# Two layers on one core: the opening of the second layer paired in two slots, and part of the first tile's up-projections moved to the other half of TensorE's rows

**Profile.** How to read it: one execution, slowest core, us unless ns; L and a number is a source line. 1 busy time by engine, 2 the same in 40 slices (tenths; PEclk the granted TensorE clock), 3 DMA queues, 4 the chain that set the end, 5 groups by cost and what they waited for, 6 DMA issues and landing times.

```text
span 1175.2 us, 25694 instructions
## 1 busy us (share of the span) xinstructions
PE 1167.0 (99%) x9906; PEld 1127.6 (96%) x9906; DVE 962.0 (82%) x1505; ACT 806.2 (69%) x1468; POOL 367.3 (31%) x265
## 2 busy tenths in 40 slices
PE   9999999999999999999999999999999999999998
PEld 7989999999999999999999999999999999999987
DVE  7978898878778787887878878787787878878787
ACT  5877766666667676666766666676666766666676
POOL 4994634070420606125070430705215070000000
PEclk9999999999999999999999999999999999999999
DMA  8511111110111101111111111101111000100001
GB/s 211 138 51 29 37 27 35 25 33 12 23 35 29 35 11 18 35 28 35 17 22 29 25 35 28 35 9 21 35 29 35 13 17 3 26 2 15 1 1 28
DMA packets 113173, 37.32 MB, mean 32 GB/s; under 512 B 101662, under 2 KB 110878, under 8 KB 113052
## 3 DMA queue, kind: packets, MB, share of 16 engines
q1 hardware_dynamic: 111100, 34.87, 14.1%
q10 hardware_dynamic: 1952, 0.80, 0.3%
HBM read 23.84 MB, written 6.29 MB: 26 GB/s over the span
## 4 chain that ended last, share of the span: by engine, by line
PE 94%; POOL 3%; DVE 1%; ACT 1%; issue 1%; SPq 0%; DMA 0%; POOLq 0%; DVEq 0%; ACTq 0%
PE y L608 49%; PE h L608 44%; POOL wd_lo L564 1%; POOL wa_lo L562 1%; POOL wo L568 1%; POOL wo L566 0%; DVE tap L1428 0%; DMA xc<-in_x_dram 0%; POOL gen L548 0%; ACT relu L1142 0%; DVE xd_lo L1533 0%; ACT gen L1131 0%; SPq L392 0%; DVE tap L1435 0%; PE y L674 0%
## 5 line engine op out<-in xcount | busy, mean ns | idle before, releaser
L608 PE MATMUL y<-g_hi,wo 64*128 64x512 f32 x3048 | 693.8, 393 | 0.2
L608 PE MATMUL y<-g_lo,wo 64*128 64x512 f32 x2032 | 514.8, 392 | 0.0
L608 PEld LDWEIGHTS y<-g_hi,wo 64*128 64x128 f32 x3048 | 412.8, 184 | 14.8 <-PE y L608 1.5
L529 POOL TENSOR_TENSOR tap<-xc,gen 128x768 f32<-128x768 f32 x98 | 150.9, 1546 | 575.2 <-DVE xd_lo L1515 555.1
L608 PEld LDWEIGHTS y<-g_lo,wo 64*128 64x128 f32 x2032 | 297.4, 184 | 2.2
L1167 ACT ACTIVATE turns<-turns 128x512 f32<-128x512 f32 x238 | 150.2, 631 | 182.5 <-DVE turns L1466 182.5
L608 PE MATMUL h<-xa_hi,wa_hi 64*128 64x512 f32 x1018 | 266.5, 396 | 0.2 <-issue 0.2
L608 PE MATMUL h<-xa_hi,wa_lo 64*128 64x512 f32 x1018 | 261.9, 391 | 0.0
L608 PE MATMUL h<-xa_lo,wa_hi 64*128 64x512 f32 x1018 | 261.5, 391 | 0.0
L1486 DVE TENSOR_TENSOR h<-h,turns 128x512 f32<-128x512 f32 x238 | 165.6, 696 | 114.7 <-ACT turns L1167 114.2
L1460 DVE SCALAR_TENSOR_TENSOR h<-h,relu 128x512 f32<-128x512 f32 x249 | 173.3, 696 | 55.9 <-ACT relu L1142 53.4
(11 more groups left out here) (125 smaller groups left out, 1075.1 us busy)
## 6 DMA issues: line engine op xcount, KB each, us to landing
xc<-in_x_dram SPq DMA_DIRECT2D x60, 240.0 KB
out_dram<-arena SPq DMA_DIRECT2D x62, 64.0 KB, 1.9
xt_a<-x_blocks SPq DMA_DIRECT2D x224, 16.0 KB, 1.8
arena<-in_moe_w_out_dram SPq DMA_DIRECT2D x16, 192.0 KB, 3.6
arena<-in_moe_w_in_dram SPq DMA_DIRECT2D x16, 128.0 KB, 2.7
out_dram<-arena SPq DMA_DIRECT2D x62, 32.0 KB, 1.7
xt_d<-x_blocks SPq DMA_DIRECT2D x112, 16.0 KB, 1.8
arena<-in_moe_w_in_dram SPq DMA_DIRECT2D x16, 64.0 KB, 3.4
```

What stands on the lines that cost most here:

```text
L529: pool.tensor_tensor(tap[:, k % 2, :].rearrange("p (r g) -> p r g", g=GROUP), rows[k], wk, ALU.mult).then_inc(pool_step, 1)
L608: return pe.matmul(o, w[rows, :], x[rows, :], start=start, stop=stop)
```

**Timings so far.**

| what | before |
|---|---|
| median of three runs | 1176.79 us |
| the profiled execution's own time, its span | 1176.98 us, 1175.2 us |
| PE (matmul) busy | 1167.0 us (99%) |
| PE weight loads busy | 1127.6 us (96%) |
| DVE busy | 962.0 us (82%) |
| ACT busy | 806.2 us (69%) |
| POOL busy | 367.3 us (31%) |
| granted TensorE clock | 1.00 |
| chain that ended last | PE 94%, POOL 3%, DVE 1%, ACT 1%, issue 1% |
| matmuls that started in 40 to 50, 60 to 70, 90 to 100 us | 77, 61, 87 |

**Task.**

```python
def _moe_ref(x, w_in, w_out):          # w_in 192 x 2048, w_out 2048 x 192
    h = np.maximum(x @ w_in, 0.0)
    return (h * h @ w_out).astype(np.float32)

def _moe2_ref(x, w_in, w_out):
    h = x @ w_in
    g = h * np.cos(h)
    return (g @ w_out).astype(np.float32)
```

**Modification.** Five things are changed. (1) In slots 6 to 15 one or two of the three up halves of the last 64 channels go from TOP to BOTTOM; for it SyncE copies the weights' and x's rows to the other partitions. (2) The catch-up after slot 17 is in halves. (3) Slots 19 and 20 become `opening_slot`: both layers' halves interleaved, with x2 wanted near the slot's start. (4) The x2 steps of tile 1 come before `high(17)` and `low(17)`; x2's last 64 channels are summed into PSUM and split from there. (5) The second tile's rows are made two slots earlier and loaded ahead of the next softmax weights, the softmax steps of part 1 stand ahead of slot 0, the Sin table is loaded a slot later, and four weight pieces are split later.

```diff
-        return (SLOTS - 3, SLOTS - 9)[t] if t < PEEL else TURN
+        return (SLOTS - 4, SLOTS - 8)[t] if t < PEEL else TURN
...
+        FIRST_MOVED = 3
-        CONV_SLOTS = (1, 1, 2, 2, 3, 4, 5, 6, 7, 8, 9, 10, 11)
+        CONV_SLOTS = (0, 0, 1, 1, 2, 2, 3, 4, 5, 6, 7, 8, 9)
-        HI_AT = {4: 2, 5: 4, 6: 5, 7: 6, 8: 8, 9: 9, 10: 11, 11: 13, 12: 15, 13: 18, 14: 20, 15: 22}
+        HI_AT = {4: 2, 5: 4, 6: 5, 7: 6, 8: 8, 9: 9, 10: 11, 11: 13, 12: 19, 13: 21, 14: 23, 15: 25}
-        SOFTMAX_AFTER = {0: [(1, 2), (1, 3), (1, 4)]}
-        SOFTMAX_AFTER.update({n: [(n - 1, 0)] for n in range(3, 10)})
+        SOFTMAX_AFTER = {n: [(n - 1, 0)] for n in range(3, 10)}
-        SIN_AFTER = 16
+        SIN_AFTER = 17
+        def moved_down(n):
+            return () if not FIRST_MOVED * PF <= n < SLOTS else (0, 1) if n % 2 else (1,)
+        def y1_d_sum(t):
+            return first_sums(0)[DD:P, 1, :] if t == 1 else y1_part
...
+            def copy_head_weights(pc):
+                cols, odd = slice(pc * PIECE, (pc + 1) * PIECE), slice(pc * PIECE + P, (pc + 1) * PIECE)
+                sp.wait_ge(piece_ready[pc], 2)
+                for w, at in ((wd_lo, cols), (wd_hi, odd)):
+                    sp.dma_start(w[DD:P, at].bitcast(F32), w[0:DD, at].bitcast(F32)).then_inc(head_w_copied[pc], 16)
...
+            load_rows(1)
             load_gen(sp, 1)
-            load_rows(1)
+            sp.wait_ge(x1_hi_ready, 2)
+            sp.dma_start(xd_hi[DD:P, 0, :].bitcast(F32), xd_hi[0:DD, 0, :].bitcast(F32)).then_inc(head_x_copied, 16)
...
-                if m <= 0:
+                if m in range(D2):
+                    opening_slot(n, m, par, of, o1, o2, f1, f2, down1)
+                    return
+                if m < 0:
                     head_slot(t, i, par, o1, down1)
                     if n == CATCH_UP:
-                        pe.wait_ge(g1_ready, k + 1)
-                        pe.wait_ge(y1_d_done, k)
-                        pe.wait_ge(down1_done, k)
-                        down_alone(*down_at(k)).then_inc(down1_done, 1)
-                    if m == 0:
-                        pe.wait_ge(x2_split, 1)
-                        up_alone(o2, 1, f2, of).then_inc(up2_done, 1)
+                        catch_down(n - D1)
...
+            def opening_slot(n, m, par, of, o1, o2, f1, f2, down):
+                k = down_of_slot(n)
+                pe.wait_ge(g1_ready, before_in_bank(n) + 1)
+                if m % PF == 0:
+                    pe.wait_ge(piece_ready[PL + m // PF], 2)
+                up_a(o1, 0, f1, par, TOP, 0, start=True)
+                pe.wait_ge(x2_hi_ready, 1)
+                up_a(o2, 1, f2, of, BOTTOM, 0, start=True)
+                up_a(o1, 0, f1, par, TOP, 1)
+                up_a(o2, 1, f2, of, BOTTOM, 2)
+                up_a(o1, 0, f1, par, TOP, 2)
+                pe.wait_ge(y1_read, 1)
+                up_a(o2, 1, f2, of, BOTTOM, 1)
+                up_d(o1, 0, f1, par, 0)
+                pe.wait_ge(x2_split, 1)
+                up_d(o2, 1, f2, of, 0)
...
+                up_a(o1, 0, f1, par, BOTTOM, 2, stop=True).then_inc(up1_done, 1)
...
             def head_slot(t, i, par, o, down):
...
                 for k in range(3):
                     last = down_a(down, BOTTOM, k, start=k == 0)
-                    last_up = up_d(o, 0, i, par, k)
+                    if k < len(kept):
+                        last_up = up_d(o, 0, i, par, kept[k])
...
+                for k in moved:
+                    last_up = up_d_bottom(o, i, k, stop=k == moved[-1])
+                last_up.then_inc(up1_done, 1)
...
 # ScalarE, slot
+                if i == Y1_AT and t == 1:
+                    x2_part(t, par)
+                    x2_high_a(t, par)
+                    x2_high_d(t, par)
                 if live(n) and m != 0:
                     high(n)
...
 # VectorE, slot
+                if i == Y1_AT and t == 1:
+                    sum_y1(t)
+                    x2_low_a(t, par)
+                    x2_low_d(t, par)
                 if live(n) and m != 0:
                     low(n)
```

More of the change, by code:

```diff
@@ L241, in conv_ffn_ffn_kernel @@
         w_copied = sem("w_copied")
+        head_w_copied = [sem(f"head_w_copied{pc}") for pc in range(PL)]
+        head_x_copied = sem("head_x_copied")
         y1_summed = sem("y1_summed")
@@ L299, in down_of_slot @@
             return n - HEAD_D1 if n <= CATCH_UP else n - D1
+        def moved_down(n):
+            return () if not FIRST_MOVED * PF <= n < SLOTS else (0, 1) if n % 2 else (1,)
         def downs_in_halves(n):
-            return n + 1 - (n > CATCH_UP - D1)
+            return n + 1
         def parts(m):
@@ L483, in _ @@
                 load_piece(pc)
+                if FIRST_MOVED <= pc - RING + 1 < PL:
+                    copy_head_weights(pc - RING + 1)
             load_rows(2)
@@ L620, in up_d, with up_d_bottom @@
                 return half(o[:, cols], w[:, f * P:(f + 1) * P], x[:, par, cols], l, **group)
+            def up_d_bottom(o, f, k, **group):
+                w = wd_lo if k == 1 else wd_hi
+                return half(o, w[:, f * P:(f + 1) * P], xd_hi[:, 0, :], BOTTOM, **group)
             def up_d_top(o, f, cols=slice(0, TOK), **group):
@@ L652, in up_alone @@
                 return up_d(o, l, f, par, 2, stop=True)
[L654 to L664, removed]
             def last_down(k, y, l, f, hi, lo):
@@ L796, in last_tail_up @@
                 down_d(down, TOP, 0)
-                pe.wait_ge(h2_left, m)
+                pe.wait_ge(h2_left, m + 1)
                 up_a(o, 1, f, of, TOP, 0, cols)
@@ L806, in last_tail_up @@
                 down_a(down, BOTTOM, 2)
-                pe.wait_ge(h2_left, m + 1)
+                pe.wait_ge(h2_left, m + 2)
                 up_a(o2, 1, f, of, TOP, 0, cols2)
@@ L947, in slot @@
                     return
-                if m <= 0:
+                if m in range(D2):
+                    opening_slot(n, m, par, of, o1, o2, f1, f2, down1)
+                    return
+                if m < 0:
                     head_slot(t, i, par, o1, down1)
                     if n == CATCH_UP:
-                        k = n - D1
-                        pe.wait_ge(g1_ready, k + 1)
-                        pe.wait_ge(y1_d_done, k)
-                        pe.wait_ge(down1_done, k)
-                        down_alone(*down_at(k)).then_inc(down1_done, 1)
-                    if m == 0:
-                        pe.wait_ge(x2_split, 1)
-                        up_alone(o2, 1, f2, of).then_inc(up2_done, 1)
+                        catch_down(n - D1)
                     return
@@ L996, in d_first @@
                         if m == D2:
-                            pe.wait_ge(y1_summed, 1)
-                            pe.wait_ge(y1_read, 1)
+                            pe.wait_ge(x2_split, 1)
                         y2_free(t, i, y2_d_ready)
@@ L1051, in slot, with catch_down @@
                 a_last()
+            def catch_down(k):
+                down = down_at(k)
+                pe.wait_ge(g1_ready, k + 1)
+                pe.wait_ge(y1_d_done, k)
+                down_d(down, TOP, 0)
+                pe.wait_ge(down1_done, k)
+                down_a(down, BOTTOM, 0)
+                down_d(down, TOP, 1).then_inc(y1_d_left, 1)
+                down_a(down, BOTTOM, 1)
+                down_a(down, BOTTOM, 2).then_inc(y1_a_left, 1)
+                pe.wait_ge(y1_d_left, downs_in_halves(k))
+                down_d(down, BOTTOM, 0)
+                pe.wait_ge(y1_a_left, downs_in_halves(k))
+                down_a(down, TOP, 0)
+                down_d(down, BOTTOM, 1, stop=True).then_inc(y1_d_done, 1)
+                down_a(down, TOP, 1)
+                down_a(down, TOP, 2, stop=True).then_inc(down1_done, 1)
@@ new lines, in opening_slot @@
+            def opening_slot(n, m, par, of, o1, o2, f1, f2, down):
[12 more added lines that the diff above has]
+                up_d(o1, 0, f1, par, 0)
+                pe.wait_ge(x2_split, 1)
+                up_d(o2, 1, f2, of, 0)
+                up_d(o1, 0, f1, par, 1)
+                up_d(o2, 1, f2, of, 1)
+                up_d(o1, 0, f1, par, 2).then_inc(h1_left, 1)
+                up_d(o2, 1, f2, of, 2).then_inc(h2_left, 1)
+                pe.wait_ge(h2_left, m + 1)
+                up_a(o2, 1, f2, of, TOP, 0)
+                pe.wait_ge(g1_ready, k + 1)
+                pe.wait_ge(down1_done, k)
+                down_a(down, BOTTOM, 0, start=True)
+                up_a(o2, 1, f2, of, TOP, 1)
+                down_a(down, BOTTOM, 1)
+                up_a(o2, 1, f2, of, TOP, 2, stop=True).then_inc(up2_done, 1)
+                down_a(down, BOTTOM, 2).then_inc(y1_a_left, 1)
+                pe.wait_ge(y1_d_done, k)
+                down_d(down, TOP, 0, start=True)
+                pe.wait_ge(h1_left, n - HEAD_D1 + 1)
+                up_a(o1, 0, f1, par, BOTTOM, 0)
+                down_d(down, TOP, 1).then_inc(y1_d_left, 1)
```

(34 more changed lines are left out.)

**Forecast.** The prediction took TensorE to set the head's pace, at 2.57 us a slot. Moved halves gain 2.6 us, VectorE's added operations lose 0.5 and the opening 0.2: about 1.9 us faster, 1174.8 us, range 1172.6 to 1177.0.

**After the run.** The kernel needs nearly the same time, 0.41% more.

| what | before | after |
|---|---|---|
| median | 1176.79 us (5 runs) | 1182.01 us (5 runs, 1181.14 to 1182.13) |
| ratio, 95% interval | | 1.0041 (1.0030 to 1.0052) |
| the profiled execution, its span | 1176.98, 1175.2 us | 1182.01, 1180.2 us |
| PE busy | 1167.0 us | 1166.9 us |

A forecast was written before the change was run, and what follows sets the result against it.

The forecast's parts named there:

- The step that failed: Scope of the change: it touches only the first 76 us; from slot 21 on the work is the same.
- the sum: Whole kernel: 2.6 us gained by moved halves, less 0.5 and 0.2 us lost, about 1.9 us faster.
- strongest way to the slower side: Head: VectorE falls behind shorter slots and the x2 split runs long, eating all and 1 us more, 1178 us; no separate chance.
- Halves moved to the other side: Slots 6 to 15: 10 halves on the fuller side, not 11; 2.3 to 3.5 us saved, 2.6 taken.
- VectorE's earlier operations: Slots 0 to 2: two row operations after each delay chunk 2's low part about 1.3 us; slot 5 loses 0.5 us.
- The opening: Slots 19 to 21: 0.6 us saved before slot 21, but slot 19 starts about 0.8 us later; 0.2 us lost.
- slot 21 is held by layer 2's chunk 0: Slot 21 waits for that chunk's low part, 5.5 us after slot 19's relu begins, so 8.5 us after slot 19.

**Why it was slower, and what the prediction had wrong.**

**The main cause** is one number of the change that has nothing to do with the head. A slot is one step of the loop, 4.4 us long once both layers run, and each tile's rows of x are turned (transposed in blocks) on VectorE and moved by copies a few slots before they are used. Tile 2's rows are turned in slot 24 in place of slot 23. The 24 copies behind the turn are issued by SyncE at 0.6 to 0.7 us each, 16.7 us in all, and ScalarE takes their result in slot 28. Started at 96.5 us they kept ScalarE waiting 2.00 us from 112.5 us on, with layer 2's Sin in its queue behind them, and TensorE then stood 2.40 us. With only this number put back, the changed kernel took 1178.98 us and not 1182.01; with only this number changed in the kernel before, that one took 1180.72 us and not 1176.9; and with the weight pieces split early in both, the turn made 1180.77 us out of 1178.05. So it is worth 2.7 to 3.8 us of the 5.2.

**The step that failed** was the sentence that the change touches only the first 76 us and that from slot 21 on the work is the same. The work was the same, but two of its dates were not. The diff's first hunk moves the turn, which the list of the five changes doesn't name, and the table of the weight pieces moves the splitting of four pieces from slots 15 to 22 into slots 19 to 25 and the two behind each; both act between slots 24 and 32. The second cost 0.9 us: with the turn put back and the pieces early again the kernel took 1178.05 us, against 1178.98, and ScalarE's relus no longer fell behind by 1.1 us between slots 24 and 28. Together the two dates are 4.0 us (1182.01 against 1178.05), more than half of the 7.1 us between the 1.9 us gained in the sum and the 5.2 us lost, and no term of the sum stood for them. The prediction's strongest way to the slower side was a VectorE that falls behind the shorter slots, and a long split of x2, layer 2's input. The profile shows neither as the main loss: the shorter slots 6 to 15 took 2.2 to 2.4 us each (2.9 us with tile 1's turn in it), and the one wait behind the x2 split, ahead of slot 19, was 0.57 us. (The sum itself, 1176.79 less 1.9, is 1174.9 and not 1174.8.)

**Halves moved to the other side, forecast 2.6 us: right.** In the changed kernel slot 6 started at 33.27 and slot 17 at 59.45 us, 26.18 us apart; before, it was 30.49 and 59.35, or 28.86 apart: 2.7 us. From the timelines of PE, after and before:

```profile
33.27 0.39 PE L629 MATMUL h<-xa_hi,wa_hi 64*128 64x512 f32 x1
```

```profile
30.49 0.47 PE L608 MATMUL h<-xa_hi,wa_hi 64*128 64x512 f32 x1
```

With the halves left where they had been (the turn and the pieces put back) the kernel took 1180.51 us, against 1178.05 with them moved: 2.5 us. These medians may hold executions that differ in VectorE's wait told below. Where two profiled executions had the same short wait, the halves brought 1.9 us up to slot 21.

**VectorE's earlier operations, forecast 0.5 us lost: the sign right, the size not.** The forecast was that two row operations after each of slots 0 to 2 bring the low part of chunk 2 1.3 us late, and slot 5 waits for it. The loss was 2.3 us by the relus (0.28 at slot 2, 2.61 at slot 5) and 2.5 by the start of slot 6, in three waits of TensorE for low parts, 0.37, 1.34 and 0.23 us long. The prediction counted the row operations and passed over the softmax steps that now stand ahead of slot 0. One of them, a `tensor_scalar` on 32 elements a partition, took 0.22 us in the kernel before and 2.02 us here, while GpSimd was splitting weights. The low part of chunk 0 behind it started 2.1 us later than before (22.69 against 20.62), and that of chunk 2, with the row operations in between, 3.6 us later (29.85 against 26.29):

```profile
18.94 2.02 DVE L1405 TENSOR_SCALAR stat<-stat 128x32 f32<-128x32 f32 x1
...
22.69 0.69 DVE L1592 TENSOR_TENSOR g_lo<-h,g_hi 128x512 fp32r<-128x512 f32 x1
...
26.65 0.69 DVE L1592 TENSOR_TENSOR g_lo<-h,g_hi 128x512 fp32r<-128x512 f32 x1
```

In the timeline of PE slot 4 starts as soon as the last of these is through, at 27.60 us:

```profile
27.60 0.47 PE L629 MATMUL h<-xa_hi,wa_hi 64*128 64x512 f32 x1 [1.34 <-DVE g_lo L1592]
```

In an execution where that same `tensor_scalar` took 1.01 us (the changed kernel with only the weight pieces early again), the low part of chunk 2 came 1.4 us later than before (27.70 us) and slot 5's relu 0.46 us late and not 2.6. These are the forecast's 1.3 and 0.5, but in part by luck: 0.8 us of the 1.4 stood already at the low part of chunk 0 (21.38 against 20.62 us), ahead of the row operations. The term that was missing is the `tensor_scalar`. Putting all these operations back to their old places, with the turn in slot 23 in both, did not make the kernel faster (1179.09 us, against 1178.98 with them early): slot 6 then came to the copies of the weights' rows 1.97 us too soon. So this loss hides a second limit behind it, and not all of it can be won back. With the short wait, slot 21 started at 75.12 us, against 76.35 in a kernel that is the same up to there and had a `tensor_scalar` of 2.32 us: 1.2 us of 2.1 came through.

**The opening (slots 19 and 20, in which layer 2 starts), forecast 0.2 us lost: right in kind, too small.** Slot 17 started 0.1 us late and slot 21 1.03 us late, so it cost 0.9 us. Slot 21 came 9.04 us after slot 19, where 8.5 was forecast and 9.15 measured before. The forecast was that slot 21 is held by layer 2's chunk 0, not by the number of halves; so it was: TensorE stood 1.39 us ahead of slot 21, and from the start of slot 19's relu to the end of that chunk's low part it took 5.40 us (5.5 forecast). Slot 19 started 1.14 us later than before (0.8 forecast), at the end of its 0.57 us wait for `low(17)`, and its relu came 3.5 us into it (3.0 forecast). No run took the opening back alone, so this cost is read from the profile only.

The sum of what was measured, by the starts of slots on TensorE: 0.3 at the start, 2.5 up to slot 6, -2.7 from the halves and 0.9 at the opening make the changed kernel 1.0 us late at slot 21 (76.39 against 75.36). By slot 25, 0.8 us of it is left (94.17 against 93.40). The late turn and the late pieces then bring it to 5.0.

**What to carry to other kernels.**

A table of slots is a table of dates: for each entry that a diff moves, find who waits for it, even where no work is added, and compare the move with the reserve in the profile. Here less than one slot was in reserve, and one slot was taken. A chain that runs through a queue of many small copies is as long as their issue (24 of them took 16.7 us here, almost four slots), so start it as early as its input allows. And in a full pipeline an engine's idle gap isn't free room for any operation: one `tensor_scalar` that took 0.22 us at one place took 1.0 to 2.3 us at another.

**What the runs showed of the hardware.**

An fp32 `tensor_scalar` of 128x32 on VectorE took 0.18 us at 5 us into each kernel, when GpSimd was idle, and 0.22 us in the kernel before at 21.64 us, where it ended as a GpSimd operation ended. In executions where it came into GpSimd's run of weight splits it took 1.01, 2.02, 2.32 and 2.33 us. From the timelines of DVE, the first in the kernel after, the second in the kernel before, the third in the kernel after with the pieces early:

```profile
5.27 0.18 DVE L1405 TENSOR_SCALAR stat<-stat 128x32 f32<-128x32 f32 x1
```

```profile
21.64 0.22 DVE L1323 TENSOR_SCALAR stat<-stat 128x32 f32<-128x32 f32 x1
```

```profile
18.82 1.01 DVE L1405 TENSOR_SCALAR stat<-stat 128x32 f32<-128x32 f32 x1
```

The timeline of POOL of the kernel after shows that run:

```profile
19.08 0.45 POOL L587 TENSOR_TENSOR wo<-arena,wo 128x128 fp32r<-128x128 f32 x1
19.50 0.73 POOL L589 TENSOR_TENSOR wo<-arena,wo 128x256 fp32r<-128x256 f32 x1
20.20 0.72 POOL L583 TENSOR_TENSOR wa_lo<-arena,wa_hi 128x256 fp32r<-128x256 f32 x1
21.06 0.73 POOL L585 TENSOR_TENSOR wd_lo<-arena,wd_hi 64x256 fp32r<-64x256 f32 x1
```

GpSimd's operations follow each other without a gap from 17.96 us until 20.92 us, and VectorE's ends at 20.96, in the first gap. The Trainium skill says in "SBUF — State Buffer", section "SBUF: two separate sides", that VectorE in a two-port mode and GpSimd share a port pair as an exclusive lock, held for the whole instruction. The trace fits this, though it doesn't show the mode, and adds that the wait can span several of GpSimd's instructions when they run back to back: 2.0 us and more, while the longest of these was 0.73 us. It need not last until a gap: the 1.01 us one ended at 19.83 us, 0.1 us after one GpSimd operation had ended and with the next already begun. That the lock is the reason was not tried by an experiment, and why the wait was short in some executions and long in others stays open.
